# Keys transposed by VectorE and placed by small transfers, with one buffer for the logits

### What is the reference?

```python
def _attn_ref(q, k, v, f_logit):
    f = 1.0 / (1.0 + np.exp(-f_logit))
    state = np.zeros((B, H, D, D), dtype=np.float32)
    for t in range(S):
        state = f[:, :, t, :, None] * state + np.einsum('bhd,bhe->bhde', k[:, :, t], v[:, :, t])
        y[:, :, t] = np.einsum('bhd,bhde->bhe', q[:, :, t], state)

def _moe_ref(x, w_in, w_out):
    r = np.maximum(x @ w_in, 0.0)
    return (r * r) @ w_out

def _moe2_ref(x, w_in, w_out):
    h = x @ w_in
    sp = np.where(h > 20.0, h, np.log1p(np.exp(np.minimum(h, 20.0))))
    return (h * np.tanh(sp)) @ w_out
```

### Which lines change?

For jobs 4 to 19, VectorE transposes the keys in blocks of 32x32 into `turned`, the second half of the logits' buffer, in iteration begin[j]. Sixteen transfers from SBUF to SBUF then put the blocks into their places, each from 32 partitions to 32. TensorE's transposes of jobs 4 to 23 and ScalarE's copies out of PSUM are gone. The logits of all jobs from 4 on are loaded into the first half of the buffer; each load waits until ScalarE has read the logits of the job before, and comes at another place in SyncE's order.

```diff
-        ktT, o = place(o, 2, NP, R)
+        ktT, o = place(o, 2, NP * R)
...
+        turned = fb[:, 1, :, :].rearrange("p n t -> p (n t)").rearrange("p (b n c) -> p b n c", b=4, n=NP)
...
-            return ktT[:, j % 2, :, :]
+            return ktT[:, j % 2, :].rearrange("p (n r) -> p n r", r=R)
...
+        def key_block(j, i):
+            c = min(Q, R - Q * i)
+            return ktT[:, j % 2, NP * Q * i:NP * (Q * i + c)].rearrange("p (n c) -> p n c", c=c)
...
             def load_f(j):
                 if j < NJ:
-                    if j < B + 2:
-                        sp.wait_ge(s_["sums_done"], j - B + 1)
+                    if j == B:
+                        sp.wait_ge(s_["sums_done"], 1)
                     else:
-                        sp.wait_ge(s_["exped"], j - B - 1)
-                    sp.dma_start(fb[0:R, j % 2, :, :].rearrange("p n t -> p (n t)"), fkq[j][:, 0, :]).then_inc(f_in[j % 2], 16)
+                        sp.wait_ge(s_["exped"], j - B)
+                    sp.dma_start(fb[0:R, 0, :, :].rearrange("p n t -> p (n t)"), fkq[j][:, 0, :]).then_inc(f_in[j % 2], 16)
...
+            def store_keys(j):
+                sp.wait_ge(s_["turned"], j - B + 1)
+                sp.wait_ge(s_["kv_done"], j - 1)
+                for i in range(4):
+                    for b in range(4):
+                        sp.dma_start(key_block(j, i)[Q * b:Q * b + Q, :, :],
+                                     turned[Q * i:Q * i + Q, b, :, 0:min(Q, R - Q * i)]).then_inc(kT_in[j % 2], 16)
...
             def iteration(k):
-                if (j := job(k, -2, 2)) is not None:
-                    load_f(j)
                 if (j := job(k, -1, 2)) is not None:
                     load_k(j)
+                if (j := job(k, 0, 0)) is not None and j < NJ - B:
+                    store_keys(j)
                 if (j := job(k, 1, 2)) is not None:
                     load_q(j)
                 if (j := job(k, 1, 1)) is not None:
                     load_v(j)
                 if 0 <= k < NF - AHEAD:
                     load_w(k + AHEAD)
+                if (j := job(k, -4, 1)) is not None:
+                    load_f(j)
                 if k == NF - 2:
...
             def decayed_keys(j):
                 pool.wait_ge(k_in[j % 2], 16 * (j // 2 + 1))
                 pool.wait_ge(s_["scanned"], j - B + 1)
-                pool.wait_ge(s_["kT_done"], j - 1)
+                if j < 2 * B - 2:
+                    pool.wait_ge(s_["kT_done"], j - 1 if j < B + 2 else B)
+                if j >= B + 2:
+                    pool.wait_ge(s_["turned"], min(j - 1, NJ - B) - B)
                 pool.wait_ge(s_["a_done"], j - 1)
...
-                nc.scalar.activation(e, fb[0:R, j % 2, :, :], ACT.Exp, scale=-1.0).then_inc(s_["exped"], 1)
+                nc.scalar.activation(e, fb[0:R, 0, :, :], ACT.Exp, scale=-1.0).then_inc(s_["exped"], 1)
...
-                if (j := job(k, 0, 0)) is not None:
-                    keys_out(j)
...
+            nc.vector.memset(kt[P - Q:P, :, :, :], 0.0).then_inc(s_["st_zeroed"], 1)
...
+            def turned_keys(j):
+                dve.wait_ge(s_["kt_ready"], j + 1)
+                if j > B:
+                    dve.wait_ge(kT_in[(j - 1) % 2], 256 * ((j - 1 - B) // 2 + 1))
+                nc.vector.transpose(turned.rearrange("p b n c -> p n b c"),
+                                    kt[:, j % 2, :, :].rearrange("p n (b c) -> p n b c", b=4)).then_inc(s_["turned"], 1)
...
+                if (j := job(k, 0, 0)) is not None and j < NJ - B:
+                    turned_keys(j)
...
             def keys(j):
                 pe.wait_ge(s_["kt_ready"], j + 1)
-                if j < B:
-                    pe.wait_ge(s_["p_ready"], j + 1)
-                    wait(pe, s_["kT_out"], j - 1)
-                else:
-                    pe.wait_ge(s_["xs_split"], j - 1 if j > B + 1 else 1)
-                if j == B:
-                    pe.wait_ge(s_["r1_ready"], 2)
-                if j == B + 1:
-                    pe.wait_ge(s_["kT_out"], B + 1)
+                pe.wait_ge(s_["p_ready"], j + 1)
+                wait(pe, s_["kT_out"], j - 1)
...
-                    pe.wait_ge(s_["kT_out"], min(j + 2, NJ))
-                if j == NJ - 1:
                     pe.wait_ge(s_["xs_split"], j)
...
                     pe.wait_ge(s_["a_out"], 3 if j < 2 else 4)
                 else:
+                    pe.wait_ge(kT_in[j % 2], 256 * ((j - B) // 2 + 1))
                     pe.wait_ge(s_["r1_ready"], begin[j + 1] + 1)
                 for n in range(NP):
                     for i in range(4):
                         lo, hi = Q * i, min(Q * i + Q, R)
                         v0, v1 = VALUES[i // 2]
-                        ins = nc.tensor.matmul(ps_kv(j)[lo:hi, n, :], key_rows(j)[:, n, lo:hi], v_rows(j)[:, 2 * n + i // 2, v0:v1],
+                        rows = key_rows(j)[:, n, lo:hi] if j < B else key_block(j, i)[:, n, :]
+                        ins = nc.tensor.matmul(ps_kv(j)[lo:hi, n, :], rows, v_rows(j)[:, 2 * n + i // 2, v0:v1],
...
                     scores(j)
-                if (j := job(k, -1, 0)) is not None:
-                    keys(j)
```

More of the change, by code:

```diff
@@ L147, in k_bank @@
         def k_bank(j):
-            return j % 2 if j < B else 4
+            return j % 2
         def y_bank(j):
@@ L194, in attention_ffn @@
             exped inv_f scanned logged p_ready ends_kept kt_ready gp_ready qp_ready qt_ready pc_ready
-            kT_done kT_out a_done a_out y_done kv_done s_added s_ready
+            kT_done kT_out turned a_done a_out y_done kv_done s_added s_ready
             mx_kept mx_out mx_in mx_reduced flag_ready
@@ L207, in attention_ffn @@
         q_in = [sem(f"q_in{i}") for i in range(3)]
+        kT_in = [sem(f"kT_in{i}") for i in range(2)]
         v_in = [sem(f"v_in{i}") for i in range(B)]
@@ L415, in _ @@
             load_v(4)
-            load_f(5)
             load_k(5)
             load_q(5)
+            load_f(5)
             for k in range(SPLIT):
@@ L536, in keys_out @@
                 act.wait_ge(s_["kT_done"], j + 1)
-                if j >= B:
-                    act.wait_ge(s_["kv_done"], min(j - 1, NJ - B))
-                elif j >= 2:
+                if j >= 2:
                     act.wait_ge(s_["kv_done"], j - 1)
@@ L740, in first_keys @@
                 dve.wait_ge(s_["m_ready"], j + 1)
+                if j == 0:
+                    dve.wait_ge(s_["st_zeroed"], 4)
                 wait(dve, s_["kT_done"], j - 1)
@@ L765, in mask @@
                     dve.wait_ge(s_["causal_ready"], 2)
-                    dve.wait_ge(s_["st_zeroed"], 3)
+                    dve.wait_ge(s_["st_zeroed"], 4)
                 wait(dve, s_["y_done"], j - 1)
@@ L979, in keys @@
                 pe.wait_ge(s_["kt_ready"], j + 1)
-                if j < B:
-                    pe.wait_ge(s_["p_ready"], j + 1)
-                    wait(pe, s_["kT_out"], j - 1)
-                else:
-                    pe.wait_ge(s_["xs_split"], j - 1 if j > B + 1 else 1)
-                if j == B:
-                    pe.wait_ge(s_["r1_ready"], 2)
-                if j == B + 1:
-                    pe.wait_ge(s_["kT_out"], B + 1)
+                pe.wait_ge(s_["p_ready"], j + 1)
+                wait(pe, s_["kT_out"], j - 1)
                 for n in (0, 2, 1, 3):
-                    if j < B and n % 2 == 1:
+                    if n % 2 == 1:
                         for at in (0, HC):
```

### What does the profiler show before the change?

One profiled execution on the slowest core, in us unless ns is written; L12 is line 12 of the kernel. 1 busy time (PEld: TensorE's weight loads), 2 busy tenths in 40 slices (PEclk: granted clock), 3 DMA queues, 4 the chain that ended last, 5 costly groups with the idle time before them and its releaser, 6 DMA issues.

```text
span 882.5 us, 16260 instructions
## 1 busy us (share of the span) xinstructions
PE 873.4 (99%) x6282; PEld 724.2 (82%) x6282; DVE 596.8 (68%) x1054; ACT 594.8 (67%) x1026; POOL 61.4 (7%) x71
## 2 busy tenths in 40 slices
PE   8999999999999999999999999999999999999998
PEld 7788888888888888888888888888888888888886
DVE  6978545455444444342244799999898898898886
ACT  6776564554546555544566887887887887877874
POOL 0222111111111111110000000000000000000000
PEclk9999999999999999999999999999999999999999
DMA  9654221122112111100232201101001001000101
GB/s 260 205 154 129 65 81 45 44 81 73 60 45 80 45 45 60 44 13 1 92 107 90 89 19 37 37 0 37 36 1 37 36 1 37 36 0 1 37 1 36
DMA packets 25088, 50.60 MB, mean 57 GB/s; under 512 B 2674, under 2 KB 3442, under 8 KB 25010
## 3 DMA queue, kind: packets, MB, share of 16 engines
q1 hardware_dynamic: 25010, 49.56, 17.8%
HBM read 40.11 MB, written 9.44 MB: 56 GB/s over the span
## 4 chain that ended last, share of the span: by engine, by line
PE 98%; DMA 1%; SPq 0%; issue 0%; ACT 0%; DVE 0%; ACTq 0%
PE ps L1074 45%; PE ps L1091 44%; PE ps L1048 2%; PE ps L1018 2%; PE ps L1044 2%; PE ps L996 1%; PE ps L1064 1%; DMA work<-fkq 1%; SPq L287 0%; PE ps L993 0%; PE ps L1002 0%; SPq L300 0%; DVE work L749 0%; ACT work L500 0%; ACT work L541 0%
## 5 line engine op out<-in xcount | busy, mean ns | idle before, releaser
L1074 PE MATMUL ps<-xs,w_hi 128*128 128x512 f32 x1152 | 359.1, 393 | 0.0
L1074 PEld LDWEIGHTS ps<-xs,w_hi 128*128 128x128 f32 x1152 | 213.0, 188 | 43.6 <-issue 0.2
L1091 PE MATMUL ps<-g_hi,w_lo 128*128 128x512 f32 x576 | 224.1, 389 | 0.0
L1074 PE MATMUL ps<-xs,w_lo 128*128 128x512 f32 x576 | 224.1, 389 | 0.0
L1091 PE MATMUL ps<-g_hi,w_hi 128*128 128x512 f32 x576 | 224.1, 389 | 0.0
L1091 PE MATMUL ps<-g_lo,w_hi 128*128 128x512 f32 x576 | 224.1, 389 | 0.0
L834 DVE TENSOR_TENSOR g_lo<-gb,g_hi 128x512 fp32r<-128x512 f32 x96 | 68.0, 708 | 214.4 <-ACT gb L567 214.4
L562 ACT ACTIVATE rb<-ps 128x512 f32<-128x512 f32 x96 | 57.3, 597 | 159.7 <-PE ps L1074 159.7
L1074 PEld LDWEIGHTS ps<-xs,w_lo 128*128 128x128 f32 x576 | 108.1, 188 | 22.7
L1091 PEld LDWEIGHTS ps<-g_lo,w_hi 128*128 128x128 f32 x576 | 108.1, 188 | 22.5
L1091 PEld LDWEIGHTS ps<-g_hi,w_lo 128*128 128x128 f32 x576 | 108.1, 188 | 22.4
(11 more groups left out here) (82 smaller groups left out, 747.6 us busy)
## 6 DMA issues: line engine op xcount, KB each, us to landing
work<-fkq SPq DMA_DIRECT2D x68, 224.0 KB, 3.4
stage<-w SPq DMA_DIRECT2D x24, 384.0 KB, 3.1
work<-v_tok SPq DMA_DIRECT2D x22, 256.0 KB, 3.7
x_scratch<-yo SPq DMA_DIRECT2D x6, 768.0 KB, 3.8
xs<-x_scratch SPq DMA_DIRECT2D x6, 768.0 KB, 4.8
out<-work SPq DMA_DIRECT2D x17, 256.0 KB, 2.1
yo<-w SPq DMA_DIRECT2D x8, 384.0 KB, 5.0
work<-f_tok SPq DMA_DIRECT2D x4, 224.0 KB, 3.7
```

Source lines behind the costliest of these rows:

```text
L1074: ins = nc.tensor.matmul(bank, w[:, f, k * P:(k + 1) * P], xs[:, half, part, k, :], start=k == 0 and i == 0, stop=k == KT - 1 and i == 2)
L1091: ins = nc.tensor.matmul(ps[:, 5 + d, :], w[:, f, cols], g[:, slot, :], start=f == 0 and i == 0, stop=f == NF - 1 and i == 2)
```

### How fast was the old version?

| | before |
|---|---|
| median of the runs | 885.28 us |
| span of the profiled execution | 882.5 us |
| TensorE (PE) busy | 873.4 us, 99% |
| VectorE (DVE) busy | 596.8 us, 68% |
| ScalarE (ACT) busy | 594.8 us, 67% |
| GpSimd (POOL) busy | 61.4 us, 7% |
| chain that ended last | PE 98%, DMA 1%, the rest together about 1% |
| granted TensorE clock (tenths) | 9 in all of 40 slices |

### What was expected?

The prediction took TensorE, busy 99% of the span with a gapless chain, to bound the kernel where the change acts. It summed 885.3 - 8.2 + 0.4 = 877.5 us, with a range of 876.3 to 881.5 us.

### Did it help?

New time over old: 1.0277, so slower.

| | before | after |
|---|---|---|
| median of the runs | 885.67 us (4 runs) | 910.25 us (4 runs, 908.51 to 912.06) |
| ratio | | 1.0277, 95% interval 1.0259 to 1.0295 |
| span of the profiled execution | 882.5 us | 909.3 us |

The page of the kernel after begins so. Part 1 gives the busy time of each engine, part 2 its tenths in 40 slices of the span, part 4 the chain that ended last, and part 6 the new transfers with KB each and us from issue to landing. A window is the stretch from the scores of one job to those of the next.

The account below looks back on a forecast made before the run.

Parts of the forecast that it names:

- What leaves TensorE counts in full, 8.2 us: On TensorE's gapless chain, jobs 4 to 23: removing transposes and the slowdown behind them saves 20 x 0.41 = 8.2 us.
- VectorE's transpose costs about 0.7 us and is off the path: On VectorE: the transpose, sized like its 128x512 subtraction, takes about 0.7 us; VectorE idled 9.8 of 20 us before that subtraction.
- An issue costs 0.31 to 0.43 us, as a load's does, so 5 to 7 us a job, and tile 7 is issued near 48 us: On SyncE: sixteen transfers take 5 to 7 us; weight tile 7 behind them makes ScalarE stall for about 6 us.
- The landing: After SyncE's sixteen issues: some 3 us more until the transfers land, by the weights' landing time.
- TensorE has about one and a half iterations of lead there and should wait for little; I add 0.4 us: In the first four jobs: TensorE's lead covers most of ScalarE's stall of about 6 us, adding 0.4 us.
- The increment comes over 16 us later, so it doesn't wait: In most jobs: the increment comes four iterations later, over 16 us, so it doesn't wait; the first four are tighter.
- The way to the other side: 889 us, at a chance of 6%: Early four jobs: transfers issue or land at twice the times, weights hold TensorE about 3 us each; 889 us, slower chance 0.06.

### Why was the prediction wrong?

The main cause of the outcome (910.3 instead of 885.7 us, where 877.5 were forecast): SyncE, which issues all transfers in one order, needs 10.2 to 10.9 us to issue a job's sixteen small transfers, and weight tiles stand behind them in its order. This holds up ScalarE, TensorE and at last VectorE's next transpose, so that the delay comes back in each of the early windows. With one transfer instead of sixteen (fifteen blocks left out), and all else as in the change, the kernel took 877.6 us instead of 910.3 us. With all sixteen, and the weight tiles issued ahead of them and two iterations earlier, it took 884.5 us.

- **What leaves TensorE counts in full, 8.2 us.** Right. With one transfer a job the time was 8.3 us below the kernel before, and where the windows are wide a window takes 19.38 instead of 19.79 us. Without the transposes of the last four jobs alone the kernel before took 1.4 us less by the ratio of the runs (0.5 to 2.2), where 4 x 0.41 = 1.6 us were expected.
- **VectorE's transpose costs about 0.7 us and is off the path.** Right: 704 ns in the median, and with it in place the kernel was at its fastest. The Trainium skill, "VectorE: DVE Perf Modes", section "The three transpose paths", says that VectorE only transposes blocks of 32x32 and leaves them in a grid. The change is built on that, with a transfer for each of the sixteen places of the grid, and those were what cost. They needn't be sixteen: by way of DRAM six transfers placed the same blocks.
- **An issue costs 0.31 to 0.43 us, as a load's does, so 5 to 7 us a job, and tile 7 is issued near 48 us.** Wrong. The sixteen are from one place of SBUF to another; one took 591 ns in the median and 0.63 us from start to start, though it moves 16 KB and a weight tile's issue (384 KB) mostly took 0.33 to 0.43 us. So 10.2 to 10.9 us a job. Tile 7 was issued at 57.7 us, and ScalarE idled 11.6 us for it where 6 were forecast. So the tile was 9.7 us late. Of these, 4.4 are the issues, which took 10.7 us where the forecast left 6.3. Another 3.2 are the later start of this execution (the up-projection of iteration 3 ended at 41.6 instead of 38.4 us), and 2.1 are the work up to the first issue, which took 5.4 us and not 3.3. The landing was priced too high: 1.8 us and not 3.
- **TensorE has about one and a half iterations of lead there and should wait for little; I add 0.4 us.** This is the step that failed most: 28.0 us were lost there. It took the delay as one that the lead absorbs in each window. But VectorE makes its next transpose behind work that waits for ScalarE, SyncE waits for that transpose before it issues the next sixteen, and the next weight tiles stand behind those. The loop from one job's transfers to the next took 23.0, 22.6 and 18.7 us (the first transfers of jobs 4 to 7 were issued at 46.95, 69.93, 92.52 and 111.18 us), where the windows had been 15.7, 15.7 and 11.6 us long. The chain of waits of the kernel after runs once around it (start, length):

```profile
69.20 0.72 DVE work L802
69.93 0.56 SPq L333
...
79.86 0.59 SPq L333
80.45 0.05 issue
80.50 3.83 DMA yo<-w
84.35 0.85 ACT w_hi L572
...
91.87 0.63 DVE work L802
92.52 0.57 SPq L333
```

The transpose (L802) releases the transfers (L333), behind them comes a weight tile (yo<-w), then ScalarE's split of it (L572), and in the end the next transpose, 22.7 us after the first. From the end of job 4's scores to that of job 8's TensorE took 86.8 instead of 58.8 us, and idled 21.5 us of them.
- **The increment comes over 16 us later, so it doesn't wait.** Right for the wide windows: with the change from job 8 on the kernel took 878.7 us, 6.7 us less than before. In the narrow window of job 6 it does wait. With all sixteen transfers and the weight tiles ahead TensorE stood 3.3 us until the last of that job's transfers had landed, and that kernel kept only 1.4 of the 8.2 us.
- **The way to the other side: 889 us, at a chance of 6%.** The mechanism was the right one, the early jobs holding the weights and with them TensorE. It was sized at 3 us a window; the four windows lost 28.0 us, 7 each. The forecast had nothing in its rows that could make so small a chance of it, since no transfer between two places of SBUF stood in the trace.
- **Not foreseen: the clock.** In the four early windows TensorE was busy for 65.3 us, with 57.1 us of work at the clock of before: 8.2 us of the loss are matmuls that ran slower behind a wait. After a wait of 8.4 us the stretch from 67 to 75 us ran at a mean granted clock of 0.60, and the first nine matmuls after the last early window took 3.84 instead of 2.26 us, 1.6 us more. The Trainium skill, "TensorE: Matmul & The Clock Gate", part 1, has these two levels, 1.2 and 2.4 GHz, and the lower one after idling; the trace agrees, with a granted clock of 0.60 behind that wait and 1.00 in all of the same four windows before the change, where TensorE didn't idle.
- **Open:** TensorE's first up-projection began 3.5 us later in the profiled execution. Moving the zeroing that the change adds to VectorE's prologue brought back nothing that can be measured (909.5 us). Starts from 27.6 to 28.8 us were seen in three kernels without that zeroing, and from 27.9 to 31.1 us in eight with it, one execution each.

The idea holds with another path for the blocks. With them sent through DRAM in six transfers a job and the weights issued ahead, all 20 transposes were saved and the kernel took 877.8 us, ratio 0.9906 to the kernel before. With TensorE's transposes kept for the first four jobs it took 878.7 us, ratio 0.9923.

### What carries over to other kernels?

Count a queue's issues as work in an engine's program: number times the measured time from start to start, and ask which loads stand behind them and when those are wanted. A delay on a queue that itself waits for the compute engines can come back in each window, and a TensorE that waits may also lose clock. Follow it round until it meets its own start, and compare the time around the loop with the length of the window. Many small transfers belong behind the urgent loads, or into the stages whose windows are wide.

### What did the runs show of the hardware?

- An issue of 16 KB from SBUF to SBUF held SyncE for 591 ns, and 0.63 us from start to start. The same blocks sent to DRAM in pieces of 64 KB held it for 436 ns each, and a weight tile's load of 384 KB for 0.33 us behind a pause of the queue and 0.43 us close behind another load (timeline of SyncE with the sixteen transfers and the weight tiles ahead of them). A small transfer alone behind a pause took 0.51 us. The time did not go by the bytes. What makes the first kind dearer isn't shown: the direction and the shape changed together. The second view is of one line's instructions in the kernel after, in ns.

```profile
40.09 0.33 SPq L340 DMA_DIRECT2D stage<-w  x1
...
59.80 0.43 SPq L340 DMA_DIRECT2D stage<-w  x1
```

```profile
L333 SPq DMA_DIRECT2D work<-work x256: 507/591/1576, 46.9 to 354.9; - x128
...
DMA to landing us min/median/max: 1.7/1.8/3.1
```

- The transfer landed 1.8 us after its issue, so sixteen issues took more than five times as long as one landing. The Trainium skill, "DMA: Bandwidth & Descriptors", section "Issuing engines are not separate DMA queues", calls the time to initiate a transfer "usually small relative to the DMA itself"; for these small ones the measurement differs, 0.59 us of issue beside 1.8 us to landing, and the issues add up one after the other. For a weight tile, 0.33 to 0.43 us of issue beside 3.1 us to landing, the trace agrees.
